# Attention tiles of 128 tokens of one sequence become tiles of 64 tokens of two, in 64x32 array tiles

## The diff under test

- Tiles 0 to 3 stay as they were in size. From tile 4 on a tile holds 64 tokens of each of two sequences: rows 0 to 63 are one sequence's, rows 64 to 127 the other's. Even and odd tiles take turns in the two pairs of sequences.
- Scores are 32 matmuls per tile, each with 64 rows, 32 weight columns and 64 streamed columns (before: 32 with 64 rows, 64 weight columns and 64 or 128 streamed ones).
- The state's part of y is 32 matmuls of 64 rows, 32 weight columns, 64 streamed (before: 12 of 128 rows, 32, 128). The scores' part is two times 16 of 64 rows, 32, 64 (before: 16 of 128 rows, 32, 128). The key-value product is 32 of 64 rows, 32, 48 (before: 16 of 128 rows, 32, 48).
- y lies in `sc56`, next to the scores, even heads in one bank and odd heads in the other; the key-value products of the two sequences go to `y7` and to a bank of `hid34`.
- The key-value product is now left out for the last two tiles only (`LAST_KV` is 22; it was 20, so the last four had none).
- VectorE's mask is one instruction (before four); the state's update is two additions and one product over all 128 rows; the splitting of y takes two instructions on ScalarE and on VectorE in place of one. The mask comes after the splitting in VectorE's order.
- Tables of decays for 64 tokens are made at the start: two ScalarE copies, four transposes, and a few GpSimd instructions. Loads, of the same size, have their data in the new order.

```diff
--- before.py
+++ after.py
@@ -31,6 +31,11 @@
 RK = H * HP
 NATW = 2 * RK + PAIRS * VW
 WARM_UP = 2
+L = 64
+BLOCKS_OF = [
+    [[(0, 0, 0, 0), (1, 0, 80, 1)], [(0, 1, 0, 2), (1, 1, 80, 3)], [(0, 0, 32, 0), (0, 0, 48, 1)], [(0, 1, 32, 2), (0, 1, 48, 3)]],
+    [[(2, 2, 32, 0), (2, 2, 48, 1)], [(2, 3, 32, 2), (2, 3, 48, 3)], [(1, 2, 0, 0), (2, 2, 80, 1)], [(1, 3, 0, 2), (2, 3, 80, 3)]],
+]
 
 
 C5 = 2.0 / 15.0
...
 
         def rT_of(T):
             return set_tt[T % 2][:, 0:PAIRS * P].rearrange("p (a t) -> p a t", a=PAIRS)
@@ -179,6 +196,8 @@
...
+        def kv_half_ps(T, s):
+
+            bank = y7 if s == 0 else hid1[slot_step(T) % 2]
+            return bank[:, 0:PAIRS * D]
+
+        def sc_at(g, a):
+            return 512 * g + 128 + 256 * (a // 2) + L * (a % 2)
+
+        def y_at(c, quad):
+
+            return 256 * (c + quad // 2)
+
+        def y_rows(T):
+
+            if T < TPB:
+                return [(slice(0, P), y_ps(T)[:, 0:KC * P].rearrange("p (c t) -> p c t", c=KC))]
+            return [(slice(HP * x, HP * x + HP),
+                     sc56[HP * x:HP * x + HP, 256 * x:256 * x + 768].rearrange("p (c t) -> p c t", c=KC)[:, :, 0:P])
+                    for x in range(2)]
 
@@ -491,8 +544,9 @@
                 i, j = T // TPB, T % TPB
                 act.wait_ge(s_y, T + 1)
                 after(act, s_h1, FT * (i - 1))
-                act.activation(x_h[:, i % 2, :, P * j:P * j + P],
-                               y_ps(T)[:, 0:KC * P].rearrange("p (c t) -> p c t", c=KC), ACT.Copy).then_inc(s_xh, 1)
+                for rows, y in y_rows(T):
+                    ins = act.activation(x_h[rows, i % 2, :, P * j:P * j + P], y, ACT.Copy)
+                ins.then_inc(s_xh, 1)
 
             def hi1(m):
                 if m < FT:
@@ -688,75 +748,110 @@
             def score(T):
                 pe.wait_ge(s_dec, decays(T))
                 after(pe, s_scm, 2 * (T - 1) if T < TPB else masks(T - 1))
-                if T >= TPB:
-                    pe.wait_ge(s_state, min(T if T == TPB else T - 1, LAST_KV))
                 rT, kT, dst = rT_of(T), kT_of(T), sc_ps(T)
+                if T < TPB:
+                    for a in range(PAIRS):
+                        for half in (1, 0):
+                            first = HP * half if a % 2 == 0 else HP - HP * half
+                            for g in range(2):
+                                rows, to = slice(HP * g, HP * g + HP), 512 * g + P * a
+                                mm = pe.matmul(dst[HP * half:HP * half + HP, to + first:to + P],
+                                               kT[rows, a, HP * half:HP * half + HP], rT[rows, a, first:P],
+                                               start=True, stop=True)
+                    mm.then_inc(s_sc, 1)
+                    return
+                if T == TPB:
+                    pe.wait_ge(s_state, TPB)
+                pe.wait_ge(s_xl, T - 1)
                 for a in range(PAIRS):
-                    for half in (1, 0):
-                        first = HP * half if a % 2 == 0 else HP - HP * half
+                    for quad in range(4):
+                        s = quad // 2
                         for g in range(2):
-                            rows, to = slice(HP * g, HP * g + HP), 512 * g + P * a
-                            mm = pe.matmul(dst[HP * half:HP * half + HP, to + first:to + P],
-                                           kT[rows, a, HP * half:HP * half + HP], rT[rows, a, first:P],
+                            rows, to = slice(HP * g, HP * g + HP), sc_at(g, a)
+                            mm = pe.matmul(dst[32 * quad:32 * quad + 32, to:to + L],
+                                           kT[rows, a, 32 * quad:32 * quad + 32], rT[rows, a, L * s:L * s + L],
                                            start=True, stop=True)
                 mm.then_inc(s_sc, 1)
 
-            def attend(T):
-
-                dst, v, rT, sco, st = y_ps(T), v_of(T), rT_of(T), scores_of(T), state[T % B]
+            def attend_first(T):
+
+                dst, v, sco = y_ps(T), v_of(T), scores_of(T)
                 opened = [False] * 4
-                after(pe, s_xl, T - 1 if T < TPB else T)
-                if T >= TPB:
-                    pe.wait_ge(s_state, max(TPB, T - TPB + 1))
-                    for a in range(PAIRS):
-                        for part in range(3):
-                            c, quad = divmod(3 * a + part, 4)
-                            pe.matmul(dst[32 * quad:32 * quad + 32, P * c:P * c + P],
-                                      st[:, a, 32 * part:32 * part + 32], rT[:, a, :],
-                                      start=not opened[quad], stop=False, skip_group_check=True)
+                after(pe, s_xl, T - 1)
+                pe.wait_ge(s_nat[T], 16)
+                pe.wait_ge(s_scm, masks(T))
+                for g in range(2):
+                    for turn in range(2):
+                        for quad in range(4):
+                            c, x, at, a = BLOCKS_OF[g][quad][turn]
+                            mm = pe.matmul(dst[32 * quad:32 * quad + 32, P * c:P * c + P], v[:, x, at:at + 32],
+                                           sco[:, g, a, :], start=not opened[quad], stop=(g == 1 and turn == 1),
+                                           skip_group_check=True)
                             opened[quad] = True
+                mm.then_inc(s_y, 1)
...
+            def state_part(T):
+
+                rT, pair = rT_of(T), 2 * (T % 2)
+                pe.wait_ge(s_state, max(TPB, T - 1))
+                pe.wait_ge(s_xl, T)
+                for s in range(2):
+                    for turn in range(2):
+                        for quad in range(4):
+                            for g in range(2):
+                                c, x, at, a = BLOCKS_OF[g][quad][turn]
+                                rows, to = slice(HP * g, HP * g + HP), y_at(c, quad) + L * s
+                                pe.matmul(sc56[32 * quad:32 * quad + 32, to:to + L],
+                                          state_of_group[pair + s][rows, x % 2, at:at + 32], rT[rows, a, L * s:L * s + L],
+                                          start=(s == 0 and turn == 0), stop=False, skip_group_check=True)
+
+            def attend_part(T, crossed):
+
+                v, sco = v_of(T), scores_of(T)
+                if crossed:
+                    pe.wait_ge(s_y_part, T - TPB + 1)
                 else:
-                    pe.wait_ge(s_nat[T], 16)
-                pe.wait_ge(s_scm, masks(T))
-
-                turns = [[], [], [], []]
-                for a in range(PAIRS):
-                    for part, at, head in ((0, 0, 0), (1, 32, 0), (1, 48, 1), (2, 80, 1)):
-                        c, quad = divmod(3 * a + part, 4)
-                        turns[quad].append((a, c, at, head))
-                for turn in range(4):
+                    pe.wait_ge(s_scm, masks(T))
+                for turn in range(2):
                     for quad in range(4):
-                        a, c, at, head = turns[quad][turn]
-                        mm = pe.matmul(dst[32 * quad:32 * quad + 32, P * c:P * c + P], v[:, a, at:at + 32],
-                                       sco[:, head, a, :], start=not opened[quad], stop=(turn == 3),
-                                       skip_group_check=True)
-                        opened[quad] = True
-                mm.then_inc(s_y, 1)
+                        for s in range(2):
+                            g = 1 - s if crossed else s
+                            c, x, at, a = BLOCKS_OF[g][quad][turn]
+                            rows, to = slice(HP * s, HP * s + HP), y_at(c, quad) + L * s
+                            mm = pe.matmul(sc56[32 * quad:32 * quad + 32, to:to + L], v[rows, x, at:at + 32],
+                                           sco[rows, g, a, :], start=False, stop=True, skip_group_check=True)
+                mm.then_inc(s_y if crossed else s_y_part, 1)
 
             def key_value(T):
-                if T >= LAST_KV:
-                    return
-                pe.wait_ge(s_scm, masks(T) if T < TPB else masks(T) + 2)
+
                 pe.wait_ge(s_kd, kv_count(T))
-                if T < TPB:
-                    for a in range(PAIRS):
-                        for g in range(2):
-                            mm = pe.matmul(kv_ps(T)[HP * g:HP * g + HP, D * a:D * a + D],
-                                           k_of(T)[:, P * a + HP * g:P * a + HP * g + HP],
-                                           v_of(T)[:, a, HP * g:HP * g + D], start=True, stop=True)
-                    mm.then_inc(s_kv, 1)
-                    return
+                pe.wait_ge(s_state, max(TPB, T))
+                pe.wait_ge(s_relu, slot_step(T) + LAG)
                 for a in range(PAIRS):
                     for quad in range(4):
-                        at = HP * (quad // 2)
-                        mm = pe.matmul(kv_ps(T)[32 * quad:32 * quad + 32, D * a:D * a + D],
```

(141 more changed lines are left out.)

108 lines of the change are left out of this document (70 added, 38 removed).

## What the kernel has to compute

```python
# attention; r, k, v: [4, 8, 768, 48], w, u: [8, 48]
for t in range(S):
    cur = np.einsum('bhd,bhe->bhde', u[None] * kt, vt)
    y[:, :, t] = np.einsum('bhd,bhde->bhe', rt, state + cur)
    state = w[None, :, :, None] * state + np.einsum('bhd,bhe->bhde', kt, vt)
x = y.transpose(0, 2, 1, 3).reshape(3072, 384)
# first pair of layers
h = x @ w_in;  r = np.maximum(h, 0.0);  x = (r * r) @ w_out
# second pair
h = x @ w_in2; out = (h - np.tanh(h)) @ w_out2
```

## The kernel as it stood

| what | value |
|---|---|
| median of three runs | 875.14 us |
| span of the profiled execution | 873.4 us |
| TensorE matmuls busy | 865.6 us, 99% |
| VectorE busy | 579.3 us, 66% |
| ScalarE busy | 462.9 us, 53% |
| GpSimd busy | 489.8 us, 56% |
| chain that ended last: TensorE's share | 97% |
| of it y and scores (L730, L699, L714, L752) | 2%, 4+2%, 2%, 1% or under each |
| granted TensorE clock, all 40 slices | 9 tenths or more |

### Profiler output for the unedited kernel

The page is one execution under the profiler, slowest core; times in us unless marked ns, Lnnn a source line. Parts: engine busy times, 40 slices in busy tenths (PEclk is TensorE's granted clock), DMA queues, the critical chain, the costliest instruction groups (busy, mean ns, idle before and its releaser), DMA issues.

```text
span 873.4 us, 15513 instructions
## 1 busy us (share of the span) xinstructions
PE 865.6 (99%) x6105; PEld 714.4 (82%) x6105; DVE 579.3 (66%) x838; ACT 462.9 (53%) x876; POOL 489.8 (56%) x377
## 2 busy tenths in 40 slices
PE   8999999999999999999999999999999999999998
PEld 6788888888888888888888888888888888888886
DVE  8675456646654763553465787787787787787775
ACT  7755232222312322221234868777777777777775
POOL 8756544534543544342348676666666666666664
PEclk9999999999999999999999999999999999999999
DMA  7641112203111130302122000000000100000101
GB/s 272 248 155 60 59 60 97 82 1 119 60 59 60 61 119 1 116 4 109 37 73 73 0 1 1 37 0 1 37 1 0 37 1 1 37 1 1 37 0 37
DMA packets 12312, 47.06 MB, mean 54 GB/s; under 512 B 1488, under 2 KB 2384, under 8 KB 12240
## 3 DMA queue, kind: packets, MB, share of 16 engines
q1 hardware_dynamic: 12096, 45.95, 14.8%
q10 hardware_dynamic: 144, 0.13, 0.0%
HBM read 41.36 MB, written 4.72 MB: 53 GB/s over the span
## 4 chain that ended last, share of the span: by engine, by line
PE 97%; DVE 1%; DMA 1%; POOL 0%; issue 0%; ACT 0%; DVEq 0%
PE acc L665 15%; PE acc L666 15%; PE acc L667 15%; PE hid L666 11%; PE hid L665 11%; PE hid L667 11%; PE sc L667 4%; PE sc L666 4%; PE sc L665 4%; PE y L730 2%; PE sc L699 2%; PE y L714 2%; DMA x2T<-in_nat 1%; PE sc L752 1%; PE hid L672 0%; PE hid L685 0%
## 5 line engine op out<-in xcount | busy, mean ns | idle before, releaser
L397 POOL TENSOR_TENSOR g_l<-g_f,g_h 128x512 fp32r<-128x512 f32 x96 | 126.2, 1315 | 176.1 <-ACT g_h L506 176.1
L665 PE MATMUL acc<-g_h,wout_h 128*128 128x512 f32 x564 | 222.4, 394 | 1.0 <-DVE area L964 1.0
L666 PE MATMUL acc<-g_l,wout_h 128*128 128x512 f32 x564 | 220.0, 390 | 0.0
L667 PE MATMUL acc<-g_h,wout_l 128*128 128x512 f32 x564 | 219.6, 389 | 0.0
L506 ACT ACTIVATE g_h<-g_f 128x512 fp32r<-128x512 f32 x96 | 60.6, 631 | 236.0 <-DVE g_f L986 235.0
L408 POOL TENSOR_TENSOR area<-area 128x512 f32<-128x512 f32 x96 | 126.4, 1317 | 102.5 <-ACT area L524 102.5
L665 PE MATMUL hid<-x_h,win_h 128*128 128x512 f32 (+1 forms) x435 | 169.0, 388 | 0.0
L666 PE MATMUL hid<-x_l,win_h 128*128 128x512 f32 (+1 forms) x435 | 168.7, 388 | 0.0
L667 PE MATMUL hid<-x_h,win_l 128*128 128x512 f32 (+1 forms) x435 | 168.6, 387 | 0.0
L413 POOL TENSOR_TENSOR g_l<-g_f,g_h 128x512 fp32r<-128x512 f32 x95 | 126.6, 1333 | 31.5 <-ACT g_h L539 31.5
L665 PEld LDWEIGHTS acc<-g_h,wout_h 128*128 128x128 f32 x564 | 105.8, 188 | 25.7 <-issue 2.2
(11 more groups left out here) (147 smaller groups left out, 1165.1 us busy)
## 6 DMA issues: line engine op xcount, KB each, us to landing
x2T<-in_nat SPq DMA_DIRECT2D x10, 736.0 KB, 6.0
area<-in_nat SPq DMA_DIRECT2D x10, 736.0 KB, 5.1
x2T<-in_tt SPq DMA_DIRECT2D x10, 512.0 KB, 3.7
area<-in_tt SPq DMA_DIRECT2D x10, 512.0 KB, 3.7
out<-x2T SPq DMA_DIRECT2D x17, 256.0 KB, 2.2
x2T<-in_win SPq DMA_DIRECT2D x4, 768.0 KB, 8.0
x2T<-in_wout SPq DMA_DIRECT2D x4, 768.0 KB, 8.3
area<-in_win SPq DMA_DIRECT2D x4, 768.0 KB, 4.3
```

The source lines that it names most:

```text
L397: pool.tensor_tensor(g_l[:, m % 4, :], g_f[:, m % 2, :], g_h[:, m % 4, :].bitcast(F32), ALU.subtract).then_inc(s_gl1, 1)
L665: pe.matmul(dst, wh, xh, start=first, stop=False)
L666: pe.matmul(dst, wh, xl, start=False, stop=False)
L667: return pe.matmul(dst, wl, xh, start=False, stop=last)
```

## Forecast, written ahead of the run

TensorE, 99% busy, was taken as the bound: 20 slots falling from 2.83 to 1.85 us save 19.6 us, with about 1 us of additions offset by shorter state updates, giving 856.5 us, range 852 to 866 us.

## On the chip

The edit cost 3.9% of the run time.

The changed kernel takes 909.82 us (median of four runs, 907.96 to 910.39) where the kernel before takes 875.1 us: a ratio of 1.0393, with a 95% interval from 1.0378 to 1.0408. It was forecast at 856.5 us and is 34.7 us slower.

A forecast was written before the change was run, and what follows sets the result against it.

The forecast's parts named there:

- That a slot is added to the end in full: TensorE, busy 99% of the span with dense matmuls every 0.23 us: whatever a slot takes is added to the end.
- That only matmul time counts in a slot: The 20 changed slots: 1.7 us of matmul rounds, with something for shape changes and waits 1.85 us, 0.98 us less each.
- 0.11 us a round with eight array tiles, four rounds for each of four products, 1.7 us a slot: Scores, state part, scores' part and key-value product in the new slot, at 64 or 48 columns; the slot before took 2.83 us.
- Upper and lower rows of the array work side by side: Inferred from old 64x64 scores coming every 26 ns, against about 50 ns for a 64-column key-value product.
- The strongest way to the other side: Matmul starts no closer than 26 to 28 ns: 3.4 to 3.5 us a slot, about 888 us; slower had chance 0.13.
- Small terms: Start transposes and two more key-value products add about 1 us, shorter first-state updates offset it; masks and waits fit VectorE's free third.

## Review

### Why the prediction was wrong

- **That a slot is added to the end in full: right.** TensorE is busy for 96 to 99% of the span in every kernel whose trace can be read, and in the slots of the changed kernel it waited for another engine once, 0.6 us for GpSimd.
- **That only matmul time counts in a slot: wrong, and the main cause of the outcome.** The forecast listed shapes, waits and VectorE, and never the delivery of instructions. A tile now needs 128 fp32 matmuls in one piece, where it had 60. Each leaves two pairs of a weight load and a matmul, so the slot grew from 240 such instructions in 2.8 us to 512 in 2.7 us. TensorE then stood idle 16 times for 28.1 us with no semaphore to wait for, and each time its next matmul started 2.2 to 2.8 us after a 16 KB load of instructions had begun. With the same matmuls in two pieces of 64, one step apart, that idle time is gone and the kernel takes 882.3 us instead of 909.8. And the old kernel with 68 small extra matmuls in its slot shows 19.0 us of the same idle time, with the same 2.2 to 2.8 us.
- **The clock wasn't thought of.** Behind four of the idle pieces (2.17 to 2.37 us long) the granted clock fell to 1.2 GHz for about 3.4 us, which costs the dense matmuls about 5.4 us in sum. In the kernels whose idle pieces stay under 1.8 us, or that have none, it stayed at its full level until the last few us of the run.
- **0.11 us a round with eight array tiles, four rounds for each of four products, 1.7 us a slot: mis-sized.** A slot without idle time measured 2.66 us, against 2.83 before: a gain of 0.17 us, not 0.98. A 64x32 matmul costs 19.5 ns in a row of such, 0.156 us a round of eight. With a quarter of the columns streamed about 16 ns are left, with half the weight columns 18.6, and another order changes nothing. A matmul of 16 columns costs 17.5 ns with two records (fp32) and 8.7 ns with one (bf16). So at this size one pays by the record, 8 to 10 ns, and by columns only a little. The round of 0.11 us holds for four tiles of 64x64 (0.115 us). The forecast also took it from the old key-value product (16 matmuls in 0.45 us), where 0.14 us are the change to the dense matmuls: without it they follow at 20.5 ns, 0.08 us for a round of four with 48 columns. Filling the array by doubling the number of matmuls therefore gave nearly nothing. The Trainium skill, in "TensorE: Matmul & The Clock Gate", section "Wait — 56ns, not 53.3ns?", states that starts never come closer than about 25 ns however small the matmul is. Here, with the matmuls spread over four array tiles, they do (8.7 ns), and the measurement decides, though there is a floor as it says, of another size.
- **Upper and lower rows of the array work side by side: right, by a miscount.** The scores before were taken as 32 matmuls, 26 ns each. The loop makes 16 (four pairs, two halves, two groups), 52 ns each, and the 32 in the profile's row are records, two for each. So they weren't faster than the key-value product with 64 weight columns (about 50 ns), and that comparison shows nothing. The time of the scores shows it in another way. The 16 matmuls stream 64 or 128 columns, 384 in each of the four array tiles; by the 0.22 us for 128 columns that y took, an estimate from the same slot, that is 0.66 us, and 1.3 us if the row halves took turns. Measured was 0.83 us. The description of the change carries the same error: the scores before are 16 matmuls, and the slot before has 60, not 76.
- **The strongest way to the other side** (a floor of 26 to 28 ns a matmul, 888 us) named the right kind of limit with a floor too high, 26 where 19.5 was measured, and missed the larger term.
- **Small terms:** masks, new waits and the start stayed off the path, as forecast, but for the 0.6 us named above.

What stays open: why idle pieces appear in some slots and not in others of the same content. The trace of the changed kernel has a correlation. In 15 of its 18 slots of full size a load of instructions began between 0.1 us before and 2.2 us after the slot's first matmul, and all 15 have idle time. In the other three it began later, 2.3 to 2.5 us into the slot; two of them have none, and one has a piece just behind it. No run moved the 16 KB boundaries against the slots, so that their place decides it is argued and not shown.

### What to carry to other kernels

Count instructions as well as columns: splitting an fp32 matmul into smaller array tiles pays only while the streaming time of a record, divided by the tiles that work side by side, stays above the 8 to 10 ns that a record costs here. Keep one array tile size in a stretch: a change between 64x64 and 64x32 took 0.15 us. Where a burst of small matmuls stands between long ones, look for idle time marked issue in the middle of a group with a load of instructions begun shortly before it, and spread the burst over several steps at about 0.37 us for each further change; here that gave back 27 of 35 us. Before a forecast, divide the records in a row by two where fp32 leaves two, and check the count against the loops.

### What the runs showed of the hardware that was not expected

- Instructions come by a DMA queue of their own, in 16 KB packets (48 in the run before, 69 after), and TensorE can outrun it: 512 loads and matmuls in 2.7 us led to idle pieces of 0.7 to 2.4 us, 512 in 4.0 us to pieces of 0.6 to 1.8 us; 256 in 1.4 to 1.6 us, in two consecutive steps that begin 5.9 us apart, led to none.
- All 48 idle pieces marked issue, in five kernels, ended 2.2 to 2.8 us after the start of a 16 KB load of instructions.
- An idle piece of 2.2 us can cost twice, by the piece and by 1.2 GHz for about 3.4 us behind it. It doesn't always: pieces of 2.21 us in the changed kernel and 2.29 us in the one with the scores a step later were followed by the full clock.
- An fp32 matmul of 128x32 or 64x32 costs 16 to 17.5 ns at 16 columns and 19.5 ns at 64; a bf16 one 8.7 ns at 16 columns.
- A change of the array tile size between two products took 0.15 us from start to start, where products of one size follow in 0.02 to 0.04 us.
